# An attention and mixture-of-experts kernel: other queues and engines for the loads, blocks and masks of its first two pairs of heads

**Profile.** The page is one execution under the profiler, slowest core; times in us unless marked ns, Lnnn a source line. Parts: engine busy times, 40 slices in busy tenths (PEclk is TensorE's granted clock), DMA queues, the critical chain, the costliest instruction groups (busy, mean ns, idle before and its releaser), DMA issues.

```text
span 462.8 us, 8580 instructions
## 1 busy us (share of the span) xinstructions
PE 444.4 (96%) x2876; PEld 346.2 (75%) x2877; DVE 331.2 (72%) x691; ACT 267.3 (58%) x556; POOL 78.9 (17%) x93
## 2 busy tenths in 40 slices
PE   5898999999999999999999998999999999999995
PEld 2566676776776777777766576999999999989894
DVE  4986878788778777788786762985858585858551
ACT  4875766667567566666687423773737373737340
POOL 8400202003002020030046251001010101010101
PEclk9999999999999999999999999999999999999999
DMA  7676487666956799729761438467574758484300
GB/s 137 139 147 153 97 176 230 134 153 192 200 158 169 158 249 296 201 79 203 232 240 54 182 140 264 158 216 272 170 275 165 275 153 294 142 299 136 126 1 32
DMA packets 58548, 82.10 MB, mean 177 GB/s; under 512 B 29350, under 2 KB 32406, under 8 KB 58520
## 3 DMA queue, kind: packets, MB, share of 16 engines
q1 hardware_dynamic: 54424, 75.03, 57.0%
q0 software_dynamic: 2240, 6.31, 3.5%
q10 hardware_dynamic: 1856, 0.40, 0.4%
HBM read 47.24 MB, written 17.08 MB: 139 GB/s over the span
## 4 chain that ended last, share of the span: by engine, by line
PE 85%; DVE 4%; DMA 3%; SPq 3%; ACT 1%; issue 1%; POOL 1%; POOLq 0%; ACTq 0%
PE score_ps L1382 17%; PE score_ps L1396 17%; PE score_ps L1155 14%; PE pv_ps L1183 14%; PE pT_ps L1168 13%; SPq L279 2%; PE prep_ps L1097 2%; PE score_ps L1312 1%; PE prep_ps L1200 1%; PE pT_ps L1368 1%; PE score_ps L1334 1%; PE prep_ps L1201 1%; PE prep_ps L1118 1%; SPq L283 1%; DVE split L747 1%
## 5 line engine op out<-in xcount | busy, mean ns | idle before, releaser
L780 DVE TENSOR_REDUCE one_negmax<-score_ps 128x1 f32<-128x768 f32 x96 | 91.1, 948 | 18.8 <-PE score_ps L1155 18.7
L550 ACT ACTIVATE probs<-score_ps,exp_coef 128x768 f32<-128x768 f32 x96 | 95.4, 993 | 3.9 <-DVE exp_coef L783 2.7
L562 ACT ACTIVATE probsT<-pT_ps 128x384 f32<-128x384 f32 x96 | 47.3, 492 | 76.6 <-PE pT_ps L1168 76.5
L1168 PEld LDWEIGHTS pT_ps<-ident,probs 128*128 128x128 f32 x576 | 64.8, 140 | 30.5 <-issue 19.1
L1168 PE MATMUL pT_ps<-ident,probs 128*128 128x128 f32 x576 | 81.2, 277 | 1.2 <-DVE probsT L793 1.1
L1183 PE MATMUL pv_ps<-probsT,v_in 128*64 128x384 f32 x384 | 72.6, 499 | 0.4 <-ACT xT_half L570 0.4
L793 DVE COPY probsT<-pT_ps 128x384 f32<-128x384 f32 x96 | 53.2, 554 | 23.4 <-PE pT_ps L1168 22.7
L1155 PE MATMUL score_ps<-hi_mask 128*128 128x384 f32 x192 | 57.6, 381 | 3.0 <-DMA hi_mask<-mask_rows 1.1
L439 POOL TENSOR_TENSOR whole<-split 128x384 f32<-128x384 f32 x28 | 28.0, 999 | 166.2 <-DVE split L747 166.2
L686 ACT ACTIVATE w_hi<-w_raw 128x512 fp32r<-128x512 f32 x56 | 35.1, 627 | 30.9 <-PE score_ps L1396 30.1
L1155 PE MATMUL score_ps<-lo_hi 128*128 128x384 f32 x192 | 49.4, 338 | 0.0
(11 more groups left out here) (175 smaller groups left out, 691.1 us busy)
## 6 DMA issues: line engine op xcount, KB each, us to landing
w_raw<-in_moe_w SPq DMA_DIRECT2D x16, 2048.0 KB, 8.6
lo_hi<-split SPq DMA_DIRECT2D x29, 384.0 KB, 6.8
dispatch<-zero_row SPq DMA_DIRECT2D x6, 1028.0 KB, 6.2
hi_mask<-split SPq DMA_DIRECT2D x14, 384.0 KB, 6.8
slots<-dispatch SPq DMA_DIRECT2D x7, 514.0 KB, 3.8
q_in<-in_q SPq DMA_DIRECT2D x32, 96.0 KB, 3.2
v_in<-in_v SPq DMA_DIRECT2D x8, 384.0 KB, 3.5
out_moe<-zero_row SPq DMA_DIRECT2D x6, 512.0 KB, 6.7
```

Of the source, the lines that this page charges most:

```text
L550: act.activation(probs[:, t % NP, :].rearrange("p (a c) -> p a c", a=2), score_ps[t % 2][:, :, 0:HALF], ACT.Exp, bias=exp_coef[:, t, 1:2], ...
L562: act.activation(probsT[:, j // JH, h, JH:J, (j % JH) * P:(j % JH + 1) * P], pT_ps[1][:, 0:HALF].rearrange("p (a c) -> p a c", a=JH), ACT. ...
L780: ve.tensor_reduce(one_negmax[:, t, 1:2], score_ps[t % 2][:, :, 0:HALF], AX.XY, ALU.max, negate=True).then_inc(s.max_done, 1)
L1168: last = pe.transpose(pT_ps[bank_n][:, a * P:(a + 1) * P], probs[:, t % NP, kt * P:(kt + 1) * P], ident[:])
```

**Old kernel.**

| what | before |
|---|---|
| median of 3 runs | 464.5 us (464.36 to 464.72) |
| profiled execution, its time / its span | 464.66 us / 462.8 us |
| PE busy, share of the span | 444.4 us, 96% |
| DVE / ACT / POOL busy | 331.2 / 267.3 / 78.9 us |
| first transpose of q on PE | 7.21 us |
| first scores of pair 0 | 14.68 us |
| first scores of pair 1 | 40.96 us |
| granted TensorE clock, mean | 0.999 |

**Reference program.**

```python
# q, k, v: (2, 8, 768, 64); proj: (64, 6)
q_bits = (np.einsum('bhsd,dk->bhsk', q, proj) > 0)
k_bits = (np.einsum('bhsd,dk->bhsk', k, proj) > 0)
mask = q_bucket[:, :, :, None] == k_bucket[:, :, None, :]      # the 6 bits as a number
scores = scale * np.matmul(q, k.transpose(0, 1, 3, 2))
scores = np.where(mask, scores, -1000000000.0)
attn = softmax(scores); x = attn @ v                           # (1536, 512) tokens
# moe: e = argmax(x @ w_gate); out = gate * (relu(x @ w1[e]) @ w2[e])
```

**Patch.** Pair 0's q and k loads are spread over SyncE's and ScalarE's queues, the projection moves to SyncE's behind them, and pair 1's loads follow. The second head's `hi_mask` block of pair 0 comes by DMA rather than by a ScalarE copy; the first head's lower `lo_hi` block (64x1536) is copied half by ScalarE, half by VectorE. GpSimd makes its two copies before its iotas. VectorE computes its bit offsets ahead of the projection's copy, and PE does the first half of the hash products once the high parts are there. Pair 1's k masks and its first head's q masks are issued by GpSimd, those of the second head stay with SyncE.

```diff
-    FIRST0, FIRST1 = 7, 6
+    FIRST0, FIRST1 = 8, 5
@@ SyncE
-            load_q(0, 0)
+            for h in range(2):
+                sp.dma_start(q_in[:, 0, 0:JH, h, :],
+                             q_pairs[:, h:h + 1, 0, :].rearrange("p a (j d) -> p (a j) d", j=JH)).then_inc(s.q_even, 16)
+            sp.dma_start(k_in[:, 0, :, 0, :],
+                         k_pairs[:, 0:1, :].rearrange("p a (j d) -> p (a j) d", j=J)).then_inc(s.k_even, 16)
+            for h in range(2):
+                sp.dma_start(proj_in[D * h:D * h + D, :].rearrange("p (n b) -> p n b", n=2),
+                             proj[:, None, :].broadcast_to([D, 2, BITS])).then_inc(s.proj_loaded, 16)
             load_qk(1, 1)
...
+            sp.wait_ge(s.high_ready, UNITS)
+            dst, src = part_moves(0, 1)[2]
+            sp.dma_start(dst, src).then_inc(s.first_part, 16)
             sp.wait_ge(s.low_ready, UNITS)
             dst, src = part_moves(0, 1)[1]
             sp.dma_start(dst, src).then_inc(s.first_part, 16)
...
-            move_masks(1)
+            for dst, src in q_mask_moves(1, 1):
+                sp.dma_start(dst, src).then_inc(s.masks_h1, 16)
@@ GpSimd
+            gp.wait_ge(s.high_ready, UNITS)
+            gp.wait_ge(s.low_ready, 2)
+            for h in range(2):
+                gp.tensor_copy(lo_hi[0][0:D, :, h], split[D * h:D * h + D, 0:2].bitcast(fp32))\
+                    .then_inc((s.first_h0, s.first_h1)[h], 1)
+
+            gp.wait_ge(s.scores_ready, 2)
             gp.iota(e_minus[:], [[1, E]], base=-E, channel_multiplier=0,
...
-            for i in range(1, PAIRS):
+            whole_rows(1)
+
+            gp.wait_ge(s.masks_done, 1)
+            for dst, src in k_mask_moves(1) + q_mask_moves(1, 0):
+                gp.dma_start(dst, src).then_inc(s.masks_pool, 16)
+            gp.wait_ge(s.masks_pool, MASKS0)
+            gp.sem_inc(s.masks_h0, MASKS0)
+            for i in range(2, PAIRS):
                 whole_rows(i)
@@ ScalarE
-                        act.wait_ge(s.first_part, 16)
+                        act.wait_ge(s.first_part, 32)
...
             for h in range(2):
-                act.dma_start(k_in[:, 0, :, h, :], ...)
-            for h in range(2):
-                act.dma_start(proj_in[D * h:D * h + D, :], ...)
+                act.dma_start(q_in[:, 0, JH:J, h, :],
+                              q_pairs[:, h:h + 1, 1, :].rearrange("p a (j d) -> p (a j) d", j=JH)).then_inc(s.q_even, 16)
+            act.dma_start(k_in[:, 0, :, 1, :],
+                          k_pairs[:, 1:2, :].rearrange("p a (j d) -> p (a j) d", j=J)).then_inc(s.k_even, 16)
...
-            for h in range(2):
-                act.activation(hi_mask[0][0:D, :, h], split[D * h:D * h + D, 1:3].bitcast(fp32), ACT.Copy)\
-                    .then_inc((s.first_h0, s.first_h1)[h], 1)
+            act.activation(hi_mask[0][0:D, :, 0], split[0:D, 1:3].bitcast(fp32), ACT.Copy).then_inc(s.first_h0, 1)
+            act.activation(lo_hi[0][D:P, 0, 0], split[0:D, 2].bitcast(fp32), ACT.Copy).then_inc(s.first_h0, 1)
@@ VectorE
             ve.wait_ge(s.const_v, 1)
+            bit_offsets()
             ve.wait_ge(s.proj_loaded, 32)
             for h in range(2):
                 last = ve.tensor_copy(proj_w[...], proj_in[...])
...
-            ve.tensor_copy(lo_hi[0][D:P, :, 0], split[0:D, 2:4].bitcast(fp32)).then_inc(s.first_h0, 1)
-            bit_offsets()
+            ve.tensor_copy(lo_hi[0][D:P, 1, 0], split[0:D, 3].bitcast(fp32)).then_inc(s.first_h0, 1)
             bits(0)
@@ TensorE
-                    pe.wait_ge(s.masks_h0, i * MASKS0)
+                    if isinstance(i, int) and i == 1:
+                        pe.wait_ge(s.masks_pool, MASKS0)
+                    else:
+                        pe.wait_ge(s.masks_h0, i * MASKS0)
...
-                        pe.wait_ge(s.first_part, 16)
+                        pe.wait_ge(s.first_part, 32)
...
             pe.wait_ge(s.const_v, 2)
+            pe.wait_ge(s.high_ready, UNITS)
+            hash_bits(0)
             pe.wait_ge(s.low_ready, UNITS)
-            for part in range(2):
-                hash_bits(part)
+            hash_bits(1)
```

More of the change, by code:

```diff
@@ L203, in build_program @@
             prep_T high_ready low_ready bits_ps bits_sbuf whole_ready masks_done first_h0 first_h1 first_part parts_h0 parts_h1 masks_h0
-            masks_h1 scores_ready max_done bias_ready
+            masks_h1 masks_pool scores_ready max_done bias_ready
             exp_done pT0 pT1 pT0_copied pT1_copied pv_done xT_ready tail_ps gates_ps gates_summed logits_read tail_read sums_ready
@@ L425, in _ @@
             gp.wait_ge(s.const_g, 6)
-            gp.wait_ge(s.high_ready, UNITS)
-            gp.wait_ge(s.low_ready, 2)
-            for h in range(2):
-                gp.tensor_copy(lo_hi[0][0:D, :, h], split[D * h:D * h + D, 0:2].bitcast(fp32))\
-                    .then_inc((s.first_h0, s.first_h1)[h], 1)
             def whole_rows(i):
@@ L604, in _ @@
             for h in range(2):
-                act.dma_start(k_in[:, 0, :, h, :],
-                              k_pairs[:, h:h + 1, :].rearrange("p a (j d) -> p (a j) d", j=J)).then_inc(s.k_even, 16)
-            for h in range(2):
-                act.dma_start(proj_in[D * h:D * h + D, :].rearrange("p (n b) -> p n b", n=2),
-                              proj[:, None, :].broadcast_to([D, 2, BITS])).then_inc(s.proj_loaded, 16)
+                act.dma_start(q_in[:, 0, JH:J, h, :],
+                              q_pairs[:, h:h + 1, 1, :].rearrange("p a (j d) -> p (a j) d", j=JH)).then_inc(s.q_even, 16)
+            act.dma_start(k_in[:, 0, :, 1, :],
+                          k_pairs[:, 1:2, :].rearrange("p a (j d) -> p (a j) d", j=J)).then_inc(s.k_even, 16)
             for u in range(UNITS):
@@ L719, in _ @@
             ve.wait_ge(s.const_v, 1)
[L720 to L724, removed]
             def bit_offsets():
@@ L741, in bit_offsets @@
                 ve.wait_ge(s.vchain, 7)
+            bit_offsets()
+            ve.wait_ge(s.proj_loaded, 32)
+            for h in range(2):
+                last = ve.tensor_copy(proj_w[D * h:D * h + D, 2 * BITS * h:2 * BITS * h + 2 * BITS],
+                                      proj_in[D * h:D * h + D, :])
+            last.then_inc(s.const_v, 1)
             def prep_low(i, u, bank_ps):
```

**After the run.** The kernel needs nearly the same time, 0.19% less.

| what | before | after |
|---|---|---|
| median of 20 runs each, taken together | 464.64 us | 464.22 us (463.57 to 464.78) |
| ratio after / before | | 0.9981, 95% interval 0.9973 to 0.9990 |
| span of the profiled execution | 462.8 us | 462.6 us |
| first scores of pair 0, first head | 14.68 us | 13.60 us |
| first scores of pair 0, second head | 15.77 us | 15.53 us |

The kernel became faster, by 0.4 us between the medians and by 0.5 to 1.3 us by the interval of the ratio. The forecast was 2.5 us. Five of the 20 runs of the kernel before took 465.8 to 466.4 us and none of the changed kernel's did, so the ratio, which counts them, gives more than the medians; no run shows where these five come from. The lower half of the table shows how a gain of 1.08 us at the first scores shrinks to 0.17 us at the third step.

A forecast was written before the change was run, and what follows sets the result against it. The first pair was taken as a serial latency chain, bound by no engine's total, passing gains into a PE-busy span; 464.5 - 1.4 (start) - 1.1 (pair 1's masks) = 462.0 us, 8 times in 10 between 460.7 and 463.7.

The forecast's parts named there:

- 1.4 us from pair 0's start: Pair 0's start: halved row copy and hoisted bit offsets, less hash products and 0.1 us of waiting for two DMA blocks.
- 1.1 us from pair 1's masks: Turn to pair 1: masks issued by GpSimd arrive ahead of PE's need at 39.8 us, removing about 1.1 us.
- "Whatever it loses or gains passes straight": Pair 0's first steps, a serial latency chain: any gain or loss there passes whole into a span with PE nearly always busy.
- The price of 0.1 us for waiting on the DMA blocks: Pair 0's start: waiting for the two blocks that the second head now gets by DMA costs 0.1 us.
- The start's own size, 1.5 us at the first scores: Before pair 0's first scores: halved copy 0.76 us plus hoisted offsets 0.86, together 1.6, less about 0.1 for hash products.
- the 0.1 us set aside for them: Pair 0's start: about 0.1 us taken off the gain because the hash products would then end last.
- The projection's copy stays ahead of the low parts: Pair 0's start: earlier q loads give little, as the projection's copy, until 8.46 us before, must still precede the low parts.
- "some 2 us of flight": Turn to pair 1: masks issued by 36.0 us land at 38.0, ahead of PE's need at 39.8.
- The way to the slower side: Queueing behind large moves and loads: second head 1 us late, pair 1's masks 2 us later; near 465.6 us; slower: 0.05.

**Why the prediction was wrong.**

The forecast was 462.0 us, 2.5 below 464.5: 1.4 us from pair 0's start and 1.1 us from pair 1's masks. Measured was a gain of 0.4 us between medians (0.5 to 1.3 by the ratio's interval).

**The main cause.** The change brings the first scores of pair 0 forward by 1.08 us and loses nearly all of it by the third step, where 0.17 us is left. Its second part, the earlier masks, brings little, as the transfers queue among others on nearly full DMA engines. The larger loss of the start was made by the change itself: it put GpSimd's iotas behind the second head's scores, so that GpSimd's first sum (128x384, over `split`) still ended at 18.44 us (18.46 before), and a VectorE operation on 128x2 elements that ends with that sum lasted 0.93 us. With only the iotas put back ahead of GpSimd's copies the sum ended at 17.84 us, that operation took 0.28 us, and the kernel took 463.39 us, ratio 0.9969 (0.9958 to 0.9980), where the changed kernel took 464.22, ratio 0.9981 (0.9973 to 0.9990). These are medians of different batches, 1.17 and 0.42 us below the kernel before of the same batch.

**"Whatever it loses or gains passes straight" into the rest: this step failed.** It holds only from the third step on: from there to the end of pair 0 the traced changed kernel stays 0.13 to 0.18 us ahead. The first scores' 1.08 us became 0.68 at VectorE's second maximum, because the second head's `lo_hi` block landed only at 15.4 us: PE waited 0.63 us for it, and ScalarE, which waits for the same transfers before it overwrites `split`, began the next unit only at 15.55. At the third maximum it was 0.17, because of GpSimd's sum. The price of 0.1 us for waiting on the DMA blocks was too low: two blocks instead of one raised this block's flight from 4.0 to 4.9 us. With the iotas put back and the second block copied by ScalarE again the flight was 4.0, but the first scores came only at 14.73 us and the kernel took 463.73. With the iotas put back and the loads behind the two blocks held until these had landed the flight was 4.5 us and the second and third maximum came 1.0 us earlier than before the change, but the time gained nothing measurable (463.33 against 463.39 us), so this wait was the smaller matter.

**The start's own size, 1.5 us at the first scores: too large.** VectorE's bit offsets, 0.86 us, left the path as said, but the halved copy on VectorE took 1.07 us, not 0.76. The rows fit a hold by GpSimd here too; GpSimd's first copy, of the kernel before and of the changed one:

```profile
9.72 1.46 POOL L430 CAST lo_hi<-split 64x1536 fp32r<-64x1536 f32 x1 [0.61 <-ACT split L542]
```

```profile
9.70 1.46 POOL L426 CAST lo_hi<-split 64x1536 fp32r<-64x1536 f32 x1 [1.45 <-DVE split L765]
```

It ended at 11.18 before and 11.16 after; VectorE's copy ended 0.81 and 0.41 us later. So only the part behind the hold was halved, and the copy became 0.45 us shorter. VectorE's first mask operation lasted 0.85 us instead of 0.41, while GpSimd's second copy ran until 12.89. These two holds are read from the traces only and no run took them away. The hash products did not end last, as the 0.1 us set aside for them supposed: they ended at 11.37 us, the copy at 11.57.

The Trainium skill, SBUF — State Buffer, section "SBUF: two separate sides", calls the port pair that VectorE and GpSimd share an exclusive lock: a VectorE operation in a two-port mode, or one with two SBUF inputs beside a GpSimd operation that reads SBUF, and the GpSimd operation exclude each other, and whichever starts second waits for the whole of the first. The trace agrees: the 128x2 operation, which reads two SBUF inputs, started in the changed kernel 0.10 us after GpSimd's sum over `split` and ended 0.02 us after it. In the kernel before and with the iotas put back it ended 0.01 to 0.02 us after that sum as well.

**The projection's copy stays ahead of the low parts: right.** The low parts began at 8.51 us, at 8.48 before, though q's transposes began at 6.45 instead of 7.21. The copy's old end at 8.46 fits a hold as well: its first half had taken 1.28 us, until 8.27, and GpSimd's memset ended at 8.23.

**The masks, 1.1 us: the issue was right, the flight was not.** GpSimd's four issues took 2.58 us, even less than reckoned. But the "some 2 us of flight" behind the last issue was 5.8: the issues ended at 34.82 us and PE started pair 1's first scores at 40.64. From its issue to its landing each transfer took 5.0 to 6.1 us. The 2 us had left out what the transfers share the DMA engines with: these were 89% busy or more in every microsecond from 31 to 38 us, mostly with part moves, 2.3 MB in all. With half of those moves held until the masks had landed the same flights took 1.7 to 2.4 us and PE's wait was gone, at a price of 2.91 us for the second head and 468.01 us for the kernel, in a single run. With the masks' part of the change alone the kernel took 464.28 us against 464.56, ratio 0.9994 (0.9985 to 1.0004). In the changed kernel PE's wait fell from 1.15 to 0.97 us, not to nothing; with everything changed but the masks it was 0.99 us.

The Trainium skill, DMA: Bandwidth & Descriptors, section "Issuing engines are not separate DMA queues", says that transfers begun by any engine run on the same 16 DMA engines and interleave, so that issuing from several engines saves only the time of issuing. The trace agrees: the issues ended 4.6 us earlier, and pair 1's first scores, which wait for their landing, came 0.32 us earlier.

**The way to the slower side** named the same queueing, with 1 us for the second head's start and 2 us for the masks. It came in part: PE waited 0.63 us for the second head's block, and the masks landed no later than before. It did not name GpSimd's sum, which took the larger part of the start's gain.

**What to carry to other kernels.**

When an operation is brought forward, follow the next three or four steps and not only the first: look for what did not move with it, here a DMA block and a GpSimd operation that VectorE has to wait out. Give GpSimd its side work where it delays nothing that VectorE has to wait out, here before its block copies and not just ahead of the sum. Another queue moves the issue forward and not the landing, if the DMA share of that stretch is near 1. Another order of the transfers did bring the small ones in sooner here, but made the large ones late by more than was won; fewer bytes ahead of the small transfers was not tried.

**What the runs showed of the hardware that was not expected.**

- A VectorE operation of 0.16 us lasted 0.19 to 0.93 us 22 times in the trace of the changed kernel, each time until 0.02 us after the end of one of GpSimd's sums (18.46 against 18.44 us, and 17.86 against 17.84 with the iotas put back). It took 0.16 us during GpSimd's indirect transfers.
- GpSimd issued the direct transfers of masks in 0.54 to 0.87 us each, less than its indirect ones (0.98 in the mean). From issue to landing they took 5.0 to 6.1 us with the DMA engines 89% busy or more until 38 us, and 1.7 to 2.4 us with half of the part moves held back (DMA share 0.46 from 34 to 35 us).
- Loads issued on the same queue after a block lengthened the block's flight by 0.4 us (4.9 against 4.5 with them held back, one trace of the latter), so what stands behind a transfer in its queue also counts.
